# Down products of 13 expert units as seven block products of 256 columns

### What does this kernel compute?

```python
x = attn_out.transpose(0, 2, 1, 3).reshape(B * S, H * D)   # 2304 x 512
for e in range(8):                                          # w1[e]: 512 x 1024, w2[e]: 1024 x 512
    h = np.maximum(x @ w1[e], 0.0)
    ye = h @ w2[e]
    out += P[:, e:e + 1] * ye
h = out @ w_in                                              # second MLP: 512 x 2048
return (h * np.cos(h)) @ w_out                              # 2048 x 512
```

### Which lines change?

In units 2 to 14, h (768 x 512 as two halves of 384 tokens by two of 256 hidden columns) and w2 (2 x 2 blocks of 256 x 256) are multiplied as seven block products. GpSimd makes the sums of w2 blocks and their high and low parts, as before for w1; ScalarE writes relu(h) whole (h32) and the high parts of seven h blocks, VectorE the four sums of h blocks and two of the low parts, GpSimd the other five low parts, between its conversions. Each product is 3 groups of 6 matmuls of 256 columns; P6, P4 and P5 are summed in the banks onto products that stand there, once VectorE has added those to y in pieces of 128 x 256, 24 a period.

```diff
+FIRST_BLOCK, LAST_BLOCK = 2, MOE_UNITS - 2
+BLOCK_UNITS = LAST_BLOCK + 1 - FIRST_BLOCK
+DOWN = (P2, P1, P7, P6, P4, P3, P5)
+HIGHS = (P2, P1, P7, P4, P6, P5, P3)
+LOWS_POOL = (P2, P1, P7, P4, P5)
+LOWS_DVE = (P6, P3)
+H_SLOT = {P2: 0, P1: 1, P7: 2, P6: 3, P4: 4, P3: 5, P5: 0}
+DOWN_BANK = {P2: (1, 2), P1: (5, 6), P6: (5, 6), P5: (5, 6), P7: (4, 7), P4: (4, 7), P3: (3, 0)}
+DOWN_ADDS = (P6, P4, P5)
+Y_ADDS = {"P2": (P2, 0, 0), "P1": (P1, 0, 0), "P7": (P7, 1, 1), "U2": (P6, 1, 0), "P74": (P4, 1, 0), "P3": (P3, 0, 1),
+          "U4_22": (P5, 1, 1), "U4_12": (P5, 0, 1)}
+Y_ORDER = [("P1", 0), ("P1", 1), ("P1", 2), ("P7", 0), ("P7", 1), ("P7", 2), ("P2", 0), ("P2", 1), ("P2", 2),
+           ("U2", 0), ("U2", 1), ("U2", 2), ("P74", 0), ("P74", 1), ("P74", 2), ("P3", 2), ("P3", 0), ("P3", 1),
+           ("U4_22", 0), ("U4_12", 0), ("U4_22", 1), ("U4_12", 1), ("U4_22", 2), ("U4_12", 2)]
+Y_BEFORE = {"P2": "P1", "P74": "U2", "U4_22": "P7", "U4_12": "P3"}
+NY = len(Y_ORDER)
...
+        w2_slot, h_slot = 4 * 2 * 2 * HALF_F, 4 * 2 * 2 * TOK
+        w2_block = {i: place(f"w2_block{i}", [PART, 2, 2, HALF_F], F32R,
+                             x2_at[0] + n * w2_slot if n < 3 else w2_at + (n - 3) * w2_slot)[0] for n, i in enumerate(DOWN)}
+        h32 = place("h32", [PART, 2, FC, TOK], F32, staged_at)[0]
+        s3 = place("s3", [PART, 2, TOK], F32, x_sum_at)[0]
+        h_block = [place(f"h_block{n}", [PART, 2, 2, TOK], F32R,
+                         hh_at + n * h_slot if n < 4 else x2_at[1] + (n - 4) * h_slot)[0] for n in range(6)]
+        a11, a12, a21, a22 = h32[:, 0, 2:4, :], h32[:, 0, 0:2, :], h32[:, 1, 2:4, :], h32[:, 1, 0:2, :]
+        h_source = {P2: a12, P1: a11, P7: s3[:, :, :], P4: a22, P6: a11, P5: a21, P3: a12}
...
             def load_w1(unit):
-                sp.wait_ge(w2_ok, FC * unit)
+                if not isinstance(unit, int) or FIRST_BLOCK < unit <= LAST_BLOCK + 1:
+                    sp.wait_ge(b_ok, PRODUCTS * (unit - FIRST_BLOCK))
+                else:
+                    sp.wait_ge(w2_ok, FC * (plain_unit(unit - 1) + 1))
                 load_w(wA, unit)
             def load_w2(unit):
-                sp.wait_ge(w1_ok, PRODUCTS * (unit + 1))
+                sp.wait_ge(w1_ok, PRODUCTS * unit + W1_ORDER.index(P5) + 1)
                 load_w(wB, unit)
...
+            def block_sums(v):
+                n = v - FIRST_BLOCK
+                pool.wait_ge(w_in, 16 * (2 * v + 2))
+                b11, b12 = raw[:, 2:4, 0:HALF_F], raw[:, 2:4, HALF_F:UF]
+                b21, b22 = raw[:, 0:2, 0:HALF_F], raw[:, 0:2, HALF_F:UF]
+                nc.gpsimd.tensor_tensor(w_sum[:, 0, :, :], b22, b12, ALU.subtract).then_inc(b_diff, 1)
+                pool.wait_ge(b_diff, 4 * n + 1)
+                nc.gpsimd.tensor_tensor(b12, b12, b11, ALU.subtract).then_inc(b_diff, 1)
+                pool.wait_ge(b_diff, 4 * n + 2)
+                nc.gpsimd.tensor_tensor(w_sum[:, 1, :, :], b22, b12, ALU.subtract).then_inc(b_diff, 1)
+                pool.wait_ge(b_diff, 4 * n + 3)
+                nc.gpsimd.tensor_tensor(w_sum[:, 2, :, :], b21, w_sum[:, 1, :, :], ALU.subtract).then_inc(b_diff, 1)
+            def block_slot(v, i):
+                n, at = v - FIRST_BLOCK, DOWN.index(i)
+                if i == P4:
+                    pool.wait_ge(b_diff, 4 * (n + 1))
+                src = {P1: raw[:, 2:4, 0:HALF_F], P2: raw[:, 0:2, 0:HALF_F], P6: w_sum[:, 1, :, :],
+                       P3: raw[:, 0:2, HALF_F:UF], P5: raw[:, 2:4, HALF_F:UF], P7: w_sum[:, 0, :, :],
+                       P4: w_sum[:, 2, :, :]}[i]
+                if not isinstance(v, int):
+                    used = pool.to_reg(PRODUCTS * SUB * (PAIR_TILES * n - 1) + SUB * (at + 1))
+                    pool.wait_ge(const_step, 1)
+                    pool.wait_ge(b_down, used)
+                elif v > FIRST_BLOCK:
+                    pool.wait_ge(b_down, PRODUCTS * SUB * (PAIR_TILES * n - 1) + SUB * (at + 1))
+                elif at >= 3:
+                    pool.wait_ge(down, ROWS * FIRST_BLOCK)
+                nc.gpsimd.tensor_copy(w2_block[i][:, 0, :, :], src).then_inc(b_hi, 1)
+                pool.wait_ge(b_hi, PRODUCTS * n + at + 1)
+                nc.gpsimd.tensor_tensor(w2_block[i][:, 1, :, :], src, w2_block[i][:, 0, :, :].bitcast(F32),
+                                        ALU.subtract).then_inc(b_ok, 1)
+            def block_low(v, t, i):
+                p = PAIR_TILES * (v - FIRST_BLOCK) + t
+                to = h_block[H_SLOT[i]]
+                pool.wait_ge(b_high, PRODUCTS * p + HIGHS.index(i) + 1)
+                nc.gpsimd.tensor_tensor(to[:, 1, :, :], h_source[i], to[:, 0, :, :].bitcast(F32),
+                                        ALU.subtract).then_inc(low_pool, 1)
+            def block_unit(v):
+                block_slot(v, P2)
+                block_slot(v, P1)
+                block_low(v, 0, P2)
+                block_slot(v, P7)
+                block_slot(v, P6)
+                block_low(v, 0, P1)
+                block_slot(v, P4)
+                block_low(v, 0, P7)
+                block_slot(v, P3)
+                block_low(v, 0, P4)
+                block_slot(v, P5)
+                block_low(v, 0, P5)
+                w1_sums(v + 1)
+                for i in LOWS_POOL:
+                    block_low(v, 1, i)
+                w1_slot(v + 1, P1)
+                w1_slot(v + 1, P2)
+                block_low(v, 2, P2)
+                w1_slot(v + 1, P3)
+                block_low(v, 2, P1)
+                w1_slot(v + 1, P5)
+                block_low(v, 2, P7)
+                w1_slot(v + 1, P6)
+                block_low(v, 2, P4)
+                block_low(v, 2, P5)
+                w1_slot(v + 1, P7)
+                w1_slot(v + 1, P4)
...
+            def down_product(v, t, i):
+                p = PAIR_TILES * (v - FIRST_BLOCK) + t
+                pe.wait_ge(b_ok, PRODUCTS * (v - FIRST_BLOCK) + DOWN.index(i) + 1)
+                if i in LOWS_POOL:
+                    pe.wait_ge(low_pool, len(LOWS_POOL) * p + LOWS_POOL.index(i) + 1)
+                else:
+                    pe.wait_ge(low_dve, len(LOWS_DVE) * p + LOWS_DVE.index(i) + 1)
+                h = h_block[H_SLOT[i]]
+                for n in range(SUB):
+                    if n != 1 and i in DOWN_ADDS:
+                        pe.wait_ge(b_y, NY * p + y_added({P6: "P1", P4: "P7", P5: "U2"}[i], 1 if n == 0 else 2))
+                    to = bank[DOWN_BANK[i][n // 2]][:, n % 2 * HALF_F:(n % 2 + 1) * HALF_F]
+                    for c in range(2):
+                        for k, (x, w) in enumerate(((0, 0), (0, 1), (1, 0))):
+                            last = nc.tensor.matmul(to, h[:, x, c, n * PART:(n + 1) * PART], w2_block[i][:, w, c, :],
+                                                    start=(c == 0 and k == 0 and n != 1 and i not in DOWN_ADDS),
+                                                    stop=(c == 1 and k == 2), skip_group_check=True)
+                    last.then_inc(b_down, 1)
+            def block_period(v, t, behind_block=True):
+                for n in range(PER_TILE):
+                    product(v, PAIR_TILES * v + t, n, behind_block)
+                for i in DOWN:
+                    down_product(v, t, i)
...
+            for t in range(PAIR_TILES):
+                block_period(FIRST_BLOCK, t, t > 0)
+            with pe.Fori(FIRST_BLOCK + 1, LAST_BLOCK + 1) as u:
                 for t in range(PAIR_TILES):
-                    period(u, u * PAIR_TILES + t)
+                    block_period(u, t)
...
+            def block_period(p):
+                b = p - FIRST_BLOCK * PAIR_TILES
+                def relu32(k):
+                    _, to, (j, f), _, _ = CHUNKS[k]
+                    act.wait_ge(added, NH * p + k + 1)
+                    nc.scalar.activation(h32[:, j, f, :], bank[to][:, 0:TOK], ACT.Relu).then_inc(h32_ok, 1)
+                def high(i):
+                    if i in (P2, P1, P4):
+                        act.wait_ge(h32_ok, NH * b + {P2: 3, P1: 4, P4: 8}[i])
+                    else:
+                        act.wait_ge(s_ok, 4 * b + {P7: 1, P5: 2, P6: 3, P3: 4}[i])
+                    if i == P5:
+                        act.wait_ge(b_down, PRODUCTS * SUB * b + SUB * (DOWN.index(P2) + 1))
+                    nc.scalar.activation(h_block[H_SLOT[i]][:, 0, :, :], h_source[i], ACT.Copy).then_inc(b_high, 1)
+                keep(p, 0, to=h32)
+                keep(p, 1, to=h32)
+                relu32(0)
+                keep(p, 2, to=h32)
+                relu32(1)
+                keep(p, 3, to=h32)
+                keep(p, 4, to=h32)
+                relu32(2)
+                keep(p, 5, to=h32)
+                high(P2)
+                keep(p, 6, to=h32)
+                relu32(3)
+                high(P1)
+                keep(p, 7, to=h32)
+                for k in range(4, NH):
+                    relu32(k)
+                for i in HIGHS[2:]:
+                    high(i)
...
```

(149 more changed lines are left out.)

27 lines of the change are left out of this document (14 added, 13 removed).

### What does the profiler show before the change?

How to read it: one execution, slowest core, us unless ns; L and a number is a source line. 1 busy time by engine, 2 the same in 40 slices (tenths; PEclk the granted TensorE clock), 3 DMA queues, 4 the chain that set the end, 5 groups by cost and what they waited for, 6 DMA issues and landing times.

```text
span 2032.8 us, 33080 instructions
## 1 busy us (share of the span) xinstructions
PE 2013.4 (99%) x11030; PEld 1799.4 (89%) x11030; DVE 993.8 (49%) x2054; ACT 690.7 (34%) x1657; POOL 677.6 (33%) x642
## 2 busy tenths in 40 slices
PE   8999999999999999999999999999999999999999
PEld 6778889899899898998998998999989888898998
DVE  6763554553343443433434433434434357766666
ACT  7752122122221221221222222212212354655655
POOL 4456414141422223141424222231414687423210
PEclk9999999999999999999999999999999999999999
DMA  5586654553644644644635545545446578644644
GB/s 161 160 295 258 256 236 160 208 230 153 242 189 179 235 194 172 237 173 193 246 147 231 208 173 223 208 159 237 189 178 258 199 300 305 257 175 192 235 156 155
DMA packets 99147, 424.99 MB, mean 209 GB/s; under 512 B 28432, under 2 KB 28432, under 8 KB 93968
## 3 DMA queue, kind: packets, MB, share of 16 engines
q1 hardware_dynamic: 99088, 424.20, 54.4%
HBM read 386.42 MB, written 37.75 MB: 209 GB/s over the span
## 4 chain that ended last, share of the span: by engine, by line
PE 96%; DVE 2%; issue 1%; ACT 1%; DMA 0%; DVEq 0%; SPq 0%; ACTq 0%
PE bank L636 33%; PE bank L653 31%; PE mix_bank L653 16%; PE mix_bank L636 9%; PE bank L548 2%; PE mix_bank L586 2%; PE bank L569 1%; PE bank L599 1%; DVE h_lo L1179 1%; PE bank L670 0%; PE mix_bank L599 0%; DVE probs L955 0%; DVE h_turn L1165 0%; DVE sums L972 0%; DVE h_gate L1172 0%
## 5 line engine op out<-in xcount | busy, mean ns | idle before, releaser
L636 PE MATMUL bank<-ring,w 128*128 128x384 f32 x3960 | 723.0, 336 | 4.8 <-issue 2.6
L636 PEld LDWEIGHTS bank<-ring,w 128*128 128x128 f32 x3960 | 692.1, 188 | 11.9 <-issue 3.7
L653 PE MATMUL bank<-w,h_hi 128*128 128x512 f32 x1920 | 593.0, 390 | 0.8 <-DVE h_lo L1179 0.8
L813 ACT ACTIVATE h_turn<-bank 128x384 f32<-128x384 f32 x360 | 176.4, 490 | 1025.0 <-PE bank L636 1023.5
L653 PEld LDWEIGHTS bank<-w,h_hi 128*128 128x128 f32 x1920 | 359.4, 188 | 73.3 <-DVE h_lo L1179 1.2
L653 PE MATMUL bank<-w,h_lo 128*128 128x512 f32 x960 | 375.1, 391 | 0.0
L653 PE MATMUL mix_bank<-w,h_hi 128*128 128x512 f32 x960 | 297.2, 391 | 2.9 <-DVE h_lo L1179 2.9
L430 POOL CAST w<-raw 128x512 fp32r<-128x512 f32 x80 | 51.8, 647 | 619.2 <-PE bank L636 619.2
L1085 DVE SCALAR_TENSOR_TENSOR h_lo<-bank,h_hi 128x384 fp32r<-128x384 f32 x288 | 159.5, 554 | 155.5 <-ACT h_hi L818 151.0
L636 PE MATMUL mix_bank<-ring,w 128*128 128x384 f32 x1080 | 216.7, 335 | 0.0
L1108 DVE SCALAR_TENSOR_TENSOR y<-bank,route,y 128x512 f32 x168 | 120.3, 751 | 197.2 <-PE bank L653 195.7
(11 more groups left out here) (111 smaller groups left out, 1757.4 us busy)
## 6 DMA issues: line engine op xcount, KB each, us to landing
ring<-operands SPq DMA_DIRECT2D x420, 768.0 KB, 8.1
operands<-staged SPq DMA_DIRECT2D x42, 768.0 KB, 4.4
raw<-in_wA SPq DMA_DIRECT2D x20, 1024.0 KB, 10.4
raw<-in_wB SPq DMA_DIRECT2D x20, 1024.0 KB, 6.4
k_raw<-in_kT SPq DMA_DIRECT2D x16, 288.0 KB, 2.9
q_raw<-in_qT SPq DMA_DIRECT2D x16, 288.0 KB, 3.3
out<-y SPq DMA_DIRECT2D x18, 256.0 KB, 2.8
vv<-in_v SPq DMA_DIRECT2D x32, 128.0 KB, 2.8
```

What stands on the lines that cost most here:

```text
L636: last = nc.tensor.matmul(bank[4 * f + PRODUCT_BANK[i]][:, 0:TOK], w1[:, i, w, c, fs], ring[:, i, x, c, :], start=(c == 0 and s == 0 and i ...
L653: last = nc.tensor.matmul(bank[Y_BANK[SUB * j + n]][:, :], h[:, j, f, ns], w2[:, w, f, :], start=(f == order[0] and s == 0), stop=(f == or ...
L813: nc.scalar.activation(h_turn[:, j, f, :], bank[src][:, 0:TOK], ACT.Copy, scale=scale).then_inc(kept, 1)
```

### How long did it take before?

| | before |
|---|---|
| time, median of 3 | 2033.93 us (2033.3 to 2035.88) |
| profiled execution | 2034.59 us, span 2032.8 us |
| TensorE matmul busy | 2013.4 us (99%) |
| TensorE weight load busy | 1799.4 us (89%) |
| VectorE busy | 993.8 us (49%) |
| ScalarE busy | 690.7 us (34%) |
| GpSimd busy | 677.6 us (33%) |
| granted TensorE clock | 0.999 |

### What was expected?

The prediction took TensorE to bound the kernel, busy all of a 31.0 us period. Its terms were 2034 - 47 + 20 + 8 = 2015 us; it predicted 2014 us, range 1990 to 2065, with chance 0.63 of faster.

### Did it help?

Change in run time: +6.7%.

The changed kernel takes 2171.32 us (median, 2167.99 to 2175.86), against 2034.59 us for the kernel before in the same comparison: a ratio of 1.0674, 95% interval 1.0653 to 1.0695. It is slower by 137 us; 2014 us was predicted (the terms add up to 2015), with a range of 1990 to 2065.

A forecast was written before the change was run, and what follows sets the result against it.

The forecast's parts named there:

- TensorE bounds the kernel, its matmuls fit columns plus 0.014 us, and 126 of 256 columns take 15.2 us: Down products: 126 matmuls of 256 columns at 0.121 us replace 72 of 512 at 0.228 us, 15.2 us a period against 16.4.
- The forecast's strongest way to a slower kernel: Down products: weight loads set the pace; at 0.135 us a matmul 17.0 us a period, kernel about 2085 us; slower overall 0.31.
- The gain, 1.2 us a period or 47 us: Down products: 15.2 us a period instead of 16.4, so 1.2 us less, over 39 periods 47 us.
- The waits: 20 us for GpSimd in the first period of each unit and 8 us for VectorE: Down products wait for GpSimd's alternating conversions and remainders, 1 to 2 us a unit; VectorE's serial sums add 0.2 us a period.

### Why was the prediction wrong?

**The outcome's main cause.** GpSimd's new work (five low parts of h blocks a period, beside the weights' sums and conversions) and VectorE's sums and low parts, which read two SBUF operands, hold each other up while TensorE waits for their results; and in GpSimd's single queue low parts stand behind conversions. With GpSimd's low parts (subtractions that read SBUF) replaced by fills that only write, in the same place of the queue and with the same waits, the kernel fell from 2171.3 to 2079.9 us; with weight sums and conversions cut to 8 of 256 columns as well it took 2008.6 us, less than the 2034 us of the kernel before. So 91 us go with the subtractions and 71 with the conversions. The fills are also 0.45 us shorter than a subtraction (1.40 and 1.85 us undisturbed), so not all of the 91 us is reading. A bound comes from the pair with short conversions, where the same replacement saved 92 us: ahead of it TensorE had waited 42.3 us for VectorE's low parts and 13.9 us for GpSimd's (from 600 to 1600 us). VectorE itself waited for no result of GpSimd's there, so its share, three quarters, comes from operations that GpSimd's subtractions stretched; at most about a quarter, some 23 us, can be due to the shorter fills (an estimate).

**TensorE bounds the kernel, its matmuls fit columns plus 0.014 us, and 126 of 256 columns take 15.2 us.** The pace and the 15.2 us are right; that TensorE still bounds the changed kernel is not, as its share of the chain that ended last fell from 96% to 64%. The down products take 15.10 us in a period without waits, 0.120 us a matmul, each with its 128-column load. The forecast's strongest way to a slower kernel, weight loads that set the pace at 0.130 us or more, named the right direction for a cause that isn't there. The Trainium skill ("TensorE: Matmul & The Clock Gate", section "LDWEIGHTS (loading the stationary operand)") puts a load at columns / 1.2 ns, an estimate of 107 ns for 128 columns; the pace of 0.120 us agrees with a load that just hides.

**The gain, 1.2 us a period or 47 us.** Mis-sized: with all sums and low parts of h left out a period took 30.09 us against 31.0, a gain of 0.91 us, 35 us over 39 periods. The up products grew from 14.6 to 15.0 us, by a wait for ScalarE's copy of a bank. The first changed unit took 5.5 us more than the others, so that kernel was 31 us faster than the one before in its comparison (2005.4 and 2036.4 us).

**The waits: 20 us for GpSimd in the first period of each unit and 8 us for VectorE.** This is the step that failed: 28 us stood for waits in the sum, and it took operations of GpSimd and VectorE that run at the same time not to slow each other. The kernel with the waits is 166 us slower than the one without sums and low parts (2171.3 and 2005.4). The forecast took each operation's time as it is undisturbed, 1.9 us for a GpSimd low part by a row of the kernel before, where VectorE's operations in these units take one operand from a bank, and expected VectorE at 22 us a period and GpSimd at 66 us a unit. With the new operations side by side a sum took up to 2.39 us where 0.95 is its least, the low parts 2.2 us on average, a cast 1.34 instead of 0.61; VectorE was busy 22.0 to 24.6 us a period, and 19.6 with GpSimd's low parts gone; GpSimd was busy 73 us a unit. The share of busy time looked harmless, but the sums stand in series: each stretched one delays the next sum, the high part, the low part and at last the product. The forecast also put GpSimd's loss into the first period alone; the periods took 36.3, 32.0 and 34.6 us (first, middle and last) against 31.0 before. In the last one, w1 conversions for the next unit run beside the down products.

**A direct wait, or a delay through VectorE.** A plain wait of TensorE for GpSimd's results would be mended by not reading them. With the low parts made but neither read nor awaited by TensorE the kernel still took 2161.6 us, 10 us less than with them; left out altogether, 2009.2 us. So the direct wait is not needed for the loss: other work held up by them is enough for 152 of the 162 us, and of TensorE's 84 us of waits in that kernel (600 to 1600 us) 72 were for VectorE's low parts. The Trainium skill ("SBUF — State Buffer", section "Who interferes with whom") states that a VectorE instruction with two SBUF inputs contends with a GpSimd instruction that reads SBUF, not with one that only writes. The trace agrees on both halves: a sum of two SBUF operands that began during a GpSimd subtraction took 2.33 us and ended 0.81 us after it, and with fills in place of the subtractions the median sum was 0.96 us. Additions to y, which read a bank and one SBUF tile, stayed at 0.47 us.

**What stays open.** The 71 us of the conversions are not split between reading that collides and the order of the queue, and the share of the shorter fills in the 91 us is only bounded. The order of the queue does count: in the changed kernel one sum of VectorE's in the first period of a unit waited up to 1.7 us for GpSimd's second low part, which stood behind conversions. With fills that period still took 34.1 us, where TensorE waited 3.1 us for two fills; some 1.2 us of that is order alone, the rest conversions that VectorE's sums stretched. TensorE's granted clock was 0.982 in the changed kernel and 0.998 without GpSimd's low parts. In one last period it fell to 0.50 (1.2 GHz) for a stretch, but that period took 34.56 us and the same period of another unit, at clock 1.00, 34.58 us: the clock didn't set the time there. What made it fall is open, as a wait of 2.42 us in another period left it at 1.00.

### What carries over to other kernels?

Before moving work to GpSimd, list what VectorE does at the same time: VectorE's operations with two SBUF operands and GpSimd's operations that read SBUF held each other up here, so count their times as adding up, and where they stand in series ahead of TensorE that total must fit, not the busy share. Where GpSimd serves both a chain with a deadline and bulk conversions, look at each deadline in queue order. And a change that gains 0.9 us in 31 has to be checked for every new wait of half a microsecond.

### What did the runs show of the hardware?

- The collision is mutual: VectorE's 768-element sum of two SBUF operands went from 0.95 to as much as 2.39 us; GpSimd's low part of 768 elements went from 1.85 to as much as 2.59 us and its cast of 512 elements from 0.61 to 1.34 us.
- With fills in place of GpSimd's subtractions VectorE's sums took 0.96 us (median), and a low part of VectorE's beside two fills 0.95 us; the fills took 0.725 us for 752 and 0.578 us for 576 elements.
- VectorE's additions to y, with one operand in a bank and one tile in SBUF, took 0.47 us throughout (0.466 to 0.489), beside GpSimd's subtractions too.
- A stretch at the lower clock level (0.50 granted) cost a period nothing where other engines set its time: 34.56 us with it, 34.58 us without.
- Matmuls of 256 columns with a fresh 128-column float32 load each start every 0.120 us; the load lasts 0.19 us in the rows and still hides.
- The savings of the fills and of the short conversions added up: 91 and 71 us apart, 163 together.
